# Gate sums of the second head made on chip, a scan over all heads moved, and a first head split in columns

## The diff under test

The second head's gate row is loaded as a broadcast, clamped, logged, scaled and scanned on chip in the way of the first head's; its read from `cum_scratch` falls away. The scaling and the scan over all 32 heads move from behind the first decay to behind seven decays (step k = 2 of the first pair). The first head's q and k split goes in two column parts (0 to 256, 256 to 576); TensorE waits for the first part before its first block and for the second before its third. The loads of the first head's q and k are issued by ScalarE, and the second head's high part of q is made by ScalarE instead of GpSimd. The gate tiles lie in another place.

```diff
@@ memory
-        gate = place("gate", [HEADS, S], F32, pt_at)
...
+        gate = place("gate", [HEADS, S], F32, gate_at)
...
+        second_gate = place("second_gate", [P, S], F32, gate_at)
...
+        FIRST_COLS = ((0, 2 * P), (2 * P, S))
@@ SyncE
             sp.dma_start(first_gate[:], f[0:1, :].to_broadcast([P, S])).then_inc(first_gate_dma, 16)
-            load_qk(0, 0, True)
             sp.dma_start(gate[:], f).then_inc(gate_dma, 16)
+            sp.dma_start(second_gate[:], f[1:2, :].to_broadcast([P, S])).then_inc(second_gate_dma, 16)
...
             sp.wait_ge(gate_step, 4)
             sp.dma_start(cum_dram, gate_cum[:]).then_inc(gate_dma, 16)
             sp.wait_ge(gate_dma, 32)
-            load_decay(0, 1, True)
@@ GpSimd
-                nc.gpsimd.tensor_scalar(q_hl[hh][:, 0:S], qk_raw[hh][:, 0, :], 1.0, 1.0, ALU.mult, ALU.mult).then_inc(qk_hi, 1)
+                if not first:
+                    nc.gpsimd.tensor_scalar(q_hl[hh][:, 0:S], qk_raw[hh][:, 0, :], 1.0, 1.0, ALU.mult, ALU.mult
+                                            ).then_inc(qk_hi, 1)
...
-            nc.gpsimd.tensor_scalar(k_hh[0][:], qk_raw[0][:, 1, :], 1.0, 1.0, ALU.mult, ALU.mult).then_inc(first_hi, 1)
+            for c0, c1 in FIRST_COLS:
+                nc.gpsimd.tensor_scalar(k_hh[0][:, c0:c1], qk_raw[0][:, 1, c0:c1], 1.0, 1.0, ALU.mult, ALU.mult
+                                        ).then_inc(first_k_hi, 1)
@@ ScalarE
+            for r in range(2):
+                act.dma_start(qk_raw[0][D * r:D * r + D, :, :],
+                              qkT[0, :, :].rearrange("d (x s) -> d x s", x=2)).then_inc(qk_dma[0], 16)
             act.wait_ge(first_step, 1)
             nc.scalar.activation(first_gate[:], first_gate[:], ACT.Ln).then_inc(first_step, 1)
+            act.wait_ge(gate_step, 1)
+            nc.scalar.activation(gate_ln[:], gate[:], ACT.Ln).then_inc(gate_step, 1)
+            act.wait_ge(second_step, 1)
+            nc.scalar.activation(second_gate[:], second_gate[:], ACT.Ln).then_inc(second_step, 1)
             act.wait_ge(qk_dma[0], 32)
             act.wait_ge(consts, 2)
-            nc.scalar.activation(q_hl[0][:, 0:S], qk_raw[0][:, 0, :], ACT.Copy).then_inc(first_hi, 1)
-            act.wait_ge(gate_step, 1)
-            nc.scalar.activation(gate_ln[:], gate[:], ACT.Ln).then_inc(gate_step, 1)
+            for c0, c1 in FIRST_COLS:
+                nc.scalar.activation(q_hl[0][:, c0:c1], qk_raw[0][:, 0, c0:c1], ACT.Copy).then_inc(first_q_hi, 1)
             act.wait_ge(dve_consts, 3)
             nc.scalar.activation(table_load[:], gate_one[:, 0:1], ACT.Exp)
+            act.wait_ge(qk_dma[1], 32)
+            nc.scalar.activation(q_hl[1][:, 0:S], qk_raw[1][:, 0, :], ACT.Copy).then_inc(qk_hi, 1)
@@ VectorE
             dve.wait_ge(first_gate_dma, 16)
             nc.vector.tensor_scalar(first_gate[:], first_gate[:], F_MIN, 1.0, ALU.max, ALU.min).then_inc(first_step, 1)
+            dve.wait_ge(gate_dma, 16)
+            nc.vector.tensor_scalar(gate[:], gate[:], F_MIN, 1.0, ALU.max, ALU.min).then_inc(gate_step, 1)
             dve.wait_ge(first_step, 2)
             nc.vector.tensor_scalar(first_gate[:], first_gate[:], -(D ** 0.5), None, ALU.mult).then_inc(first_step, 1)
+            dve.wait_ge(second_gate_dma, 16)
+            nc.vector.tensor_scalar(second_gate[:], second_gate[:], F_MIN, 1.0, ALU.max, ALU.min).then_inc(second_step, 1)
...
-            dve.wait_ge(gate_dma, 16)
-            nc.vector.tensor_scalar(gate[:], gate[:], F_MIN, 1.0, ALU.max, ALU.min).then_inc(gate_step, 1)
...
-            dve.wait_ge(first_hi, 2)
-            nc.vector.tensor_tensor(k_ll[0][:], qk_raw[0][:, 1, :], f32(k_hh[0][:]), ALU.subtract).then_inc(first_lo, 1)
-            nc.vector.tensor_tensor(q_hl[0][D:P, 0:S], qk_raw[0][D:P, 0, :], f32(q_hl[0][D:P, 0:S]), ALU.subtract
-                                    ).then_inc(first_lo, 1)
+            for part, (c0, c1) in enumerate(FIRST_COLS):
+                dve.wait_ge(first_k_hi, part + 1)
+                nc.vector.tensor_tensor(k_ll[0][:, c0:c1], qk_raw[0][:, 1, c0:c1], f32(k_hh[0][:, c0:c1]), ALU.subtract
+                                        ).then_inc(first_lo, 1)
+                dve.wait_ge(first_q_hi, part + 1)
+                nc.vector.tensor_tensor(q_hl[0][D:P, c0:c1], qk_raw[0][D:P, 0, c0:c1], f32(q_hl[0][D:P, c0:c1]),
+                                        ALU.subtract).then_inc(first_lo, 1)
...
+                elif k == QB and isinstance(hp, int) and hp == 0:
+                    dve.wait_ge(second_step, 4)
...
+            def all_gates():
+                dve.wait_ge(gate_step, 2)
+                nc.vector.tensor_scalar(gate_ln[:], gate_ln[:], -(D ** 0.5), None, ALU.mult).then_inc(gate_step, 1)
+                dve.wait_ge(gate_step, 3)
+                nc.vector.tensor_tensor_scan(gate_cum[:], gate_one[0:HEADS, :], gate_ln[:], 0.0, ALU.mult, ALU.add
+                                             ).then_inc(gate_step, 1)
...
                     lower(hp, k)
+                    if first and k == 2:
+                        all_gates()
...
             for k in range(AHEAD):
                 decay(0, k)
-                if k == 0:
-
-                    dve.wait_ge(gate_step, 2)
-                    nc.vector.tensor_scalar(gate_ln[:], gate_ln[:], -(D ** 0.5), None, ALU.mult).then_inc(gate_step, 1)
-                    dve.wait_ge(gate_step, 3)
-                    nc.vector.tensor_tensor_scan(gate_cum[:], gate_one[0:HEADS, :], gate_ln[:], 0.0, ALU.mult, ALU.add
-                                                 ).then_inc(gate_step, 1)
+            dve.wait_ge(second_step, 2)
+            nc.vector.tensor_scalar(second_gate[:], second_gate[:], -(D ** 0.5), None, ALU.mult).then_inc(second_step, 1)
+            dve.wait_ge(second_step, 3)
+            nc.vector.tensor_tensor_scan(dec[1][:], gate_one[:], second_gate[:], 0.0, ALU.mult, ALU.add
+                                         ).then_inc(second_step, 1)
@@ TensorE
+                if early_pair and k == 2:
+                    pe.wait_ge(first_lo, 4)
```

More of the change, by code:

```diff
@@ L94, in mlp_attention_kernel @@
         xs_at = [top[0]]
+        xs_start = top[0]
         xh = [None, None]
@@ L101, in mlp_attention_kernel @@
                 xs_end = top[0]
+        xs_top = top[0]
         win_raw = [place(f"win_raw{p}", [P, 512], F32) for p in range(2)]
@@ L121, in mlp_attention_kernel @@
         sc = [place(f"sc{i}", [P, P * (i + 1)], F32, a) for i in range(QB)]
-        pt_at = [a[0]]
+        gate_at = [xs_start]
         pt_late = NF - -(-QB * S // 512)
@@ L136, in mlp_attention_kernel @@
         assert a[0] <= top[0]
-        gate = place("gate", [HEADS, S], F32, pt_at)
[L138 to L141, removed]
+        gate = place("gate", [HEADS, S], F32, gate_at)
+        gate_ln = place("gate_ln", [HEADS, S], F32, gate_at)
+        gate_one = place("gate_one", [P, S], F32, gate_at)
+        first_gate = place("first_gate", [P, S], F32, gate_at)
+        second_gate = place("second_gate", [P, S], F32, gate_at)
+        gate_cum = place("gate_cum", [HEADS, S], F32, gate_at)
+        assert gate_at[0] <= xs_top
         w2inh = place("w2inh", [P, KD, FF2], F32R, win_at)
@@ L180, in mlp_attention_kernel @@
         first_step = sem("first_step")
+        second_gate_dma = sem("second_gate_dma")
+        second_step = sem("second_step")
         consts = sem("consts")
@@ L189, in mlp_attention_kernel @@
         qk_hi = sem("qk_hi")
-        first_hi = sem("first_hi")
+        first_q_hi = sem("first_q_hi")
+        first_k_hi = sem("first_k_hi")
         qk_lo = sem("qk_lo")
@@ L326, in load_qk @@
                     if isinstance(g, int) and g == 2:
-                        sp.wait_ge(first_lo, 2)
+                        sp.wait_ge(first_lo, 4)
                     else:
@@ L343, in load_v, with load_decay @@
                 sp.dma_start(v_raw[hh][0:LAST, QB - 1, :], rows[P * (QB - 1):S, :]).then_inc(v_dma[hh], 16)
-            def load_decay(hp, hh, first):
+            def load_decay(hp, hh):
                 g = 2 * hp + hh
-                if not first:
-                    sp.wait_ge(sc_read, QB * g - QB)
+                sp.wait_ge(sc_read, QB * g - QB)
                 sp.dma_start(dec[hh][:], cum_dram[bass.ds(g, 1), :].to_broadcast([P, S])).then_inc(dec_dma[hh], 16)
             sp.dma_start(first_gate[:], f[0:1, :].to_broadcast([P, S])).then_inc(first_gate_dma, 16)
-            load_qk(0, 0, True)
             sp.dma_start(gate[:], f).then_inc(gate_dma, 16)
+            sp.dma_start(second_gate[:], f[1:2, :].to_broadcast([P, S])).then_inc(second_gate_dma, 16)
             sp.dma_start(ident[:], ident_in).then_inc(const_dma, 16)
@@ L371, in pair @@
                         load_v(hp + 1, hh, False)
-                        load_decay(hp + 1, hh, False)
+                        load_decay(hp + 1, hh)
             pair(0)
@@ L778, in decay @@
                     dve.wait_ge(first_step, 4)
```

(4 more changed lines are left out.)

## The computation

```python
scores = scale * np.matmul(q, k.transpose(0, 1, 3, 2))     # B, H, S, D = 4, 8, 576, 64
log_f = np.log(np.clip(f, 0.0001, 1.0))
cum = np.cumsum(log_f, axis=-1)
decay = cum[:, :, :, None] - cum[:, :, None, :]
scores = np.where(causal, -1000000000.0, scores + decay)   # the row's own cum cancels in the softmax
attn = softmax(scores)                                     # max, exp, sum + 1e-9
x = (attn @ v) laid out as (2304, 512)
h = x @ w_in; x = maximum(0.01 * h, h) @ w_out             # 512 -> 2048 -> 512
# second block: x @ w2_in (1024), h * softmax(h), layer norm, @ w2_out
```

## Baseline

| | before |
|---|---|
| profiled execution: time / span | 852.59 us / 850.6 us |
| TensorE matmul busy | 824.7 us (97%) |
| VectorE busy | 540.8 us (64%) |
| ScalarE busy | 383.2 us (45%) |
| GpSimd busy | 257.8 us (30%) |
| chain that ended last | TensorE 93%, issue 2%, ScalarE, VectorE, GpSimd 1% each |
| first score matmul starts | 10.93 us |

### Profiler output for the unedited kernel

The page is one execution under the profiler, slowest core; times in us unless marked ns, Lnnn a source line. Parts: engine busy times, 40 slices in busy tenths (PEclk is TensorE's granted clock), DMA queues, the critical chain, the costliest instruction groups (busy, mean ns, idle before and its releaser), DMA issues.

```text
span 850.6 us, 15353 instructions
## 1 busy us (share of the span) xinstructions
PE 824.7 (97%) x4792; PEld 754.1 (89%) x4792; DVE 540.8 (64%) x1227; ACT 383.2 (45%) x870; POOL 257.8 (30%) x272
## 2 busy tenths in 40 slices
PE   3999999999999999999989999999999899999998
PEld 2888888888899999999989999999998688888886
DVE  5798988889888654344324434433446888888772
ACT  4899999899921111111111111111115556665543
POOL 5678778787665200000000000000355111111100
PEclk9899999999979999999999999999999999999999
DMA  6666566656334300000000000000130333333331
GB/s 152 151 158 152 153 148 147 163 153 154 92 117 124 91 34 1 1 1 1 1 3 1 1 1 1 1 1 1 34 141 25 107 121 132 136 137 125 124 136 50
DMA packets 57502, 69.54 MB, mean 82 GB/s; under 512 B 23473, under 2 KB 40497, under 8 KB 57457
## 3 DMA queue, kind: packets, MB, share of 16 engines
q1 hardware_dynamic: 57456, 68.91, 28.5%
HBM read 55.19 MB, written 13.71 MB: 81 GB/s over the span
## 4 chain that ended last, share of the span: by engine, by line
PE 93%; issue 2%; ACT 1%; DVE 1%; POOL 1%; DMA 0%; ACTq 0%; DVEq 0%; POOLq 0%
PE bank L1114 24%; PE bank L1130 15%; PE bank L1168 10%; PE bank L1060 8%; PE bank L1134 8%; PE bank L1190 8%; PE bank L1027 6%; PE bank L1014 4%; PE bank L1010 4%; PE bank L1193 4%; PE bank L1038 1%; PE bank L1013 1%; POOL w2outl L534 0%; ACT sc L568 0%; POOL x2l L529 0%
## 5 line engine op out<-in xcount | busy, mean ns | idle before, releaser
L642 ACT ACTIVATE slope_h<-bank 128x384 f32<-128x384 f32 x96 | 47.3, 492 | 331.0 <-PE bank L1114 331.0
L892 DVE TENSOR_TENSOR g<-bank,slope_h 128x384 f32<-128x384 f32 x96 | 53.5, 558 | 209.9 <-ACT slope_h L642 209.9
L1114 PE MATMUL bank<-xl,winh 128*128 128x384 f32 x384 | 129.1, 336 | 1.6 <-issue 1.6
L1114 PE MATMUL bank<-xh,winh 128*128 128x384 f32 x384 | 129.4, 337 | 0.7 <-issue 0.7
L1114 PE MATMUL bank<-xh,winl 128*128 128x384 f32 x384 | 129.0, 336 | 0.0
L1130 PE MATMUL bank<-gh,woutl 128*128 128x384 f32 x384 | 128.3, 334 | 0.0
L1130 PE MATMUL bank<-gh,wouth 128*128 128x384 f32 x384 | 128.3, 334 | 0.0
L508 POOL TENSOR_SCALAR w2inh<-win_raw 128x512 fp32r<-128x512 f32 x8 | 5.1, 639 | 324.6 <-PE bank L1114 322.5
L568 ACT ACTIVATE sc<-sc,negmax 128x128 f32<-128x128 f32 (+4 forms) x160 | 96.1, 601 | 16.3 <-DVE negmax L784 15.0
L784 DVE CUSTOM_DVE_ANT_0 sc<-bank,dec 128x128 f32<-128x128 f32 (+4 forms) x160 | 85.9, 538 | 21.1 <-PE bank L1027 11.6
L790 DVE TENSOR_TENSOR ptl<-bank,pth 128x128 fp32r<-128x128 f32 (+4 forms) x160 | 76.8, 480 | 9.4 <-ACT pth L577 8.5
(11 more groups left out here) (108 smaller groups left out, 1761.4 us busy)
## 6 DMA issues: line engine op xcount, KB each, us to landing
qk_raw<-in_qkT SPq DMA_DIRECT2D x64, 288.0 KB, 4.2
dec<-cum_scratch SPq DMA_DIRECT2D x31, 288.0 KB, 3.3
y_scratch<-yq SPq DMA_DIRECT2D x17, 512.0 KB, 2.7
yT<-y_scratch SPq DMA_DIRECT2D x68, 128.0 KB, 2.8
win_raw<-in_w_in SPq DMA_DIRECT2D x24, 256.0 KB, 2.8
wout_raw<-in_w_out SPq DMA_DIRECT2D x18, 256.0 KB, 2.7
out_x<-o_t SPq DMA_DIRECT2D x18, 256.0 KB, 2.9
v_raw<-in_v SPq DMA_DIRECT2D x32, 128.0 KB, 2.9
```

What stands on the lines that cost most here:

```text
L1114: last = mm(o, w[:, n, k, :], x[:, k, :], start=(m == 0), stop=(m == len(passes) - 1))
```

## Expected

TensorE was taken to bound the kernel. Gains of about 0.7 us at the start, 1.5 us of idle time and 1.2 us of clock, less 0.4 us of VectorE work, made 3.0 us: 849.7 us, 8 in 10 within 847.0 to 852.6.

## Measured

Run time went up by 1.2%.

The changed kernel is slower: 861.47 us (median of 4 runs, 858.96 to 862.43) against 852.43 us for the kernel before in the same comparison (850.67 to 853.15). The ratio is 1.0116, with a 95% interval of 1.0088 to 1.0144.

What follows compares the result with a forecast made beforehand.

Steps and rivals of the forecast that it cites:

- The late scan as a block on VectorE that TensorE covers: Scan over all heads behind seven decays: a 3.2 us block with its scaling, most of it expected covered by TensorE.
- The clock, 1.2 us to be gained: Granted clock after TensorE's early idle stretches: 1.2 us of a 3.5 us loss regained as the long idle stretch shrinks.
- The start, 0.7 us to be gained: First head's column split: TensorE starts after 256 of 576 columns, saving about 0.8 us less added clamps, about 0.7 us.
- The second head's wait of 3.29 us, removed: Second head's first decay: sums made on chip before the fifth decay remove its 3.29 us wait.
- the second head's split: Second head's scores, split by GpSimd, become the next thing to wait for, a little earlier than before; no size given.
- the added VectorE work: VectorE work that the change adds, taken off the expected gain as 0.4 us.
- the predicted 3.0 us: Whole kernel: the expected net gain of 3.0 us, giving 849.7 us.
- The other side: Broadcast delays second head's q and k, 3.2 us block idles TensorE: about 1 us each, 854.0 us; chance of slower 0.08.

Runs made afterwards that it cites:

- the scan put back and the start's order changed: Changed kernel with the scan over all heads behind the first decay and the second head's clamp and logarithm behind the first head's split: 850.32 us, ratio 0.9994.

## Looking back

### Why the prediction was wrong

The main cause of the 9.0 us: the scan over all 32 heads was put behind seven decays, and the third head's decay row, which also comes from it, arrived late. VectorE waited 6.41 us for that row, TensorE stood still for 3.12 us, and the slow clock that the kernel before left at 30 us lasted to 46 us. By the fifth head's first decay TensorE was 9.5 us behind: 3.9 us more idle time and 5.6 us more work for the same 163 matmuls. With the scan alone put back behind the first decay the kernel took 852.58 us instead of 861.47 us; the kernel before took 851.73 us in that comparison and 852.43 us in the first.

**The late scan as a block on VectorE that TensorE covers.** This is the step that failed. The prediction priced the moved scan as 3.2 us of VectorE time, of which little would be seen. By the waits that block itself cost little: just behind it TensorE stood still for 0.67 us, up to 26.95 us. What was left out is the scan's second reader. The change took the second head off the trip through memory, not heads 3 to 32, and the third head's first decay in the kernel before started at 28.06 us, only 12.7 us after the scan ended there. With its end moved to 25.7 us, the scan is followed by a 1.7 us store, 2.3 us of other loads in SyncE's queue and 5.4 us from the read's issue to the decay.

**SyncE's queue.** The prediction did not ask what stands behind the wait for the scan in the queue that issues the loads. After a load at 14.03 us SyncE issues nothing until 25.70 us. The Trainium skill, DMA: Bandwidth & Descriptors, in the section on the anatomy of one DMA, says that a semaphore wait is held on the issuing sequencer before dispatch (the section is on DMAs that GpSimd issues, but the sentence speaks of any wait); the trace agrees, with that gap of over 10 us. Issuing the fourth head's q and k and the third head's v ahead of the wait, and the row first behind it, with the scan as late as in the change, brought the kernel to 855.18 us; moving the row alone gave 857.49 us, because the fourth head's split then became the next wait (2.10 us of TensorE).

**The clock, 1.2 us to be gained.** The sign was wrong. From 20 to 50 us the granted clock is 0.62, 0.67 and 0.68 in the changed kernel and 0.67, 0.99 and 1.00 before, and the tenths missing come to 10.3 us against 3.4 us; part of that falls into idle time. What it cost shows in the work: up to the fifth head's first decay the same 163 matmuls kept TensorE busy for 33.61 us instead of 28.01 us, 5.6 us more: the weight loads took 0.33 us each until 45.81 us, against 0.19 us from 47.00 us on. With the scan put back they took 26.60 us, 1.4 us less than before: a gain of about the predicted size was there once the third head's row came in time.

**The start, 0.7 us to be gained.** It became 1.7 us of loss (first matmul at 12.65 us instead of 10.93 us). The column split does shorten the last two steps ahead of TensorE (0.42 us each for the first part instead of 0.74 and 0.76 us), by 0.7 us where the prediction had 0.8 us. But VectorE and ScalarE work in order, and the second head's clamp and logarithm were put ahead of the first head's scan and copies: VectorE waited 1.73 us for the second head's gate row, until 9.88 us. The first head's q and k, now issued by ScalarE, arrived no earlier either: GpSimd began their split at 8.67 us instead of 7.97 us. The Trainium skill, in the section of the same page on issuing engines not being separate DMA queues, says that they all run on the same DMA engines and only the issuing time is saved; the trace is in line with it, with an issue at 0.74 us instead of 1.20 us and no earlier arrival. This was not the main cause: with the second head's clamp and logarithm put behind the first head's split, TensorE started at 11.4 us, and the kernel still took 861.61 us. The predicted gain was not there even so: no run started ahead of the 10.93 us of the kernel before.

**The second head's wait of 3.29 us, removed.** This was right: the second head's first decay ran at 20.50 us without a wait, 1.3 us earlier than before. What TensorE waited for next was not the second head's split, as the prediction had it, but VectorE, for 1.45 us up to 20.72 us: from 17.20 to 19.71 us VectorE scaled and scanned the second head's gates, where the sum put the added VectorE work at 0.4 us. With the scan put back and the second head's clamp and logarithm behind the first head's split, the kernel took 850.32 us, a ratio of 0.9994 (0.9977 to 1.0011): a gain near the predicted 3.0 us is seen at the fifth head in that kernel's trace (2.8 us, in the shortest of ten runs), but no gain in the time that is clear of noise.

**The other side.** The prediction's slower case, 854.0 us, saw the block and a late second head. The place was wrong and the size too small, since it held only two delays of about 1 us.

Two things stay open. Every kernel with the change lengthens a pair of heads in the steady part from 13.50 us to 13.58 us (ten pairs, from the fifth head's first decay on, take 135.0 us before and 135.8 us in the changed kernel), some 1.1 us from there to the last decay; no run isolates why. And 1.5 us of the 10.5 us by which the last decay is late come back behind it, most likely in the hand-over to the dense block, where the granted clock is low once more: 0.50 from 235 to 245 us before, 0.83 from 245 to 255 us after, in the profiled executions; no run isolates it.

### What to carry to other kernels

When a producer is moved later because its first reader no longer needs it, list all its other readers, and price for the next one the whole way: store, place in the queue, transfer beside what else is moving. In a queue that waits in order, look at every load behind the wait that is moved: loads that don't depend on it belong ahead of it. A short wait early in a kernel can be paid twice, here as 3.9 us of idle time and 5.6 us of slower work, so the same stretch of granted clock should be compared before and after.

### What the runs showed of the hardware

The granted clock reads 1.00 from the start of every trace, but the first matmuls run at the slow pace: in the kernel before the 128x512 score pass takes 0.78 us at 13.69 us and 0.47 us at 31.95 us, and in the run with the scan put back 0.78 us at 25.15 us in a stretch whose clock is given as 1.00. A matmul or a weight load of one shape is the better ruler there: the rows that show a clock of 1.00 up to 20 us do not mean full speed.

The same scan of 128x576 on VectorE took 1.35 us with GpSimd idle (10.25 us in the changed kernel), 1.89 us for the second head in the same kernel and 2.44 us with the scan put back and the start's order changed, both with GpSimd subtracting or copying for most of that time. But with the scan alone put back it took 1.36 us beside a GpSimd copy of 128x576, begun 0.3 us after it, and there the copy took 1.50 us instead of 0.67 us. In these three cases the instruction that began second was the longer one. The Trainium skill, GPSIMD Engine Reference, in its specifications, says that GpSimd shares its interfaces to the on-chip memory with VectorE; these durations agree with it, on either side, but no run isolates it.
